# Channel network on tokens in expert order: first block prepared beside the last expert tiles, outputs written by indirect rows

## The diff under test

The routing stage computes for each token, besides its place in the padded order, its rank in expert order without padding. GpSimd scatters a card of four integers for each token (padded place, probability, token number, zero) into a DRAM list at the token's rank, in 20 indirect transfers; SyncE reads three columns of the list back. The channel blocks then take the tokens by rank. The first block needs only rows of the first 10 tiles (`FIRST_TILES`), so GpSimd gathers it ahead of the split of the first channel matrix, and it is normalised and transposed within the last three steps of the expert loop. GpSimd writes the results by indirect rows. SyncE loads the weights of expert 2 ahead of the second part of the sorted rows' stores. Both splits of the second channel matrix on VectorE, and one on ScalarE, lie inside the first channel block. Buffers are laid out anew for this.

```diff
 # SyncE
-            sp.wait_ge(s_pos, 1)
...
-            for b in range(B):
-                sp.dma_start(pd[b, 0:BODY, :]...).then_inc(s_posd, 16)
...
             for t in range(2, 2 + RING):
                 keep_rows(t)
-            sp.wait_ge(s_posd, 32 * B)
-            for o in range(2):
-                sp.dma_start(pos_t[:, o, :], ...).then_inc(s_post, 16)
+            for half in range(2):
+                sp.wait_ge(w_sp[half], 2)
+                load_expert(2, half)
             for t in range(2 + RING, MT):
                 keep_rows(t)
-            with sp.Fori(2, E) as e:
+            sp.wait_ge(s_card, 16 * TT)
+            for o in range(3):
+                sp.dma_start(by_rank[:, o, :], rank_dram.rearrange("(t p) o -> p t o", p=P)[:, :, o]).then_inc(s_post, 16)
+            with sp.Fori(3, E) as e:
...
 # GpSimd
             for t in range(2 + RING, MT):
                 gather_rows(t)
             pool.wait_ge(s_plan, 1)
+            pool.wait_ge(s_rank, 1)
+            for t in range(TT):
+                rows = P if t % NJ < NJ - 1 else TAIL
+                pool.indirect_dma_start(rank_dram, bass.IndirectOffsetOnAxis(rank_i[0:rows, t:t + 1].bitcast(U32), 0),
+                                        card[0:rows, t, :], None).then_inc(s_card, 16)
...
-            split_later(E, 0)
-            pool.wait_ge(m_st[0], 16 * (MT // 2 + 1))
-            pool.wait_ge(m_st[1], 16 * (MT // 2))
-            pool.wait_ge(s_post, 32)
...
+            pool.wait_ge(s_post, 48)
+            for r in range(RING):
+                pool.wait_ge(s_rs[r], 16 * len(range(2 + r, MT, RING)))
+            for par in range(2):
+                pool.wait_ge(m_st[par], 16 * len(range(par, FIRST_TILES, 2)))
             gather(0)
+            split_later(E, 0)
+            pool.wait_ge(m_st[0], 16 * (MT // 2 + 1))
+            pool.wait_ge(m_st[1], 16 * (MT // 2))
             gather(1)
             for b in range(NB):
-                if b >= 2:
-                    pool.wait_ge(c_st[b % 2], (b // 2) * 16 * TB)
-                    gather(b)
+                for j in range(TB):
+                    t = b * TB + j
+                    pool.wait_ge(c_o, t + 1)
+                    pool.indirect_dma_start(out_r, bass.IndirectOffsetOnAxis(by_rank[:, 2, t:t + 1].bitcast(U32), 0),
+                                            xm[b % 2][:, j, :], None).then_inc(c_st[b % 2], 16)
+                if b + 2 < NB:
+                    pool.wait_ge(c_st[b % 2], (b // 2 + 1) * 16 * TB)
+                    gather(b + 2)
...
 # TensorE, one step of the expert loop
                 if more:
                     rows_transposed(t + 1, 1 - par)
+                elif has_tile:
+                    transposed_at(0, 0, 0)
+                else:
+                    transposed_at(0, 0, 2)
                 if has_prev:
                     second_product(t - 1)
+                if has_tile and not more:
+                    transposed_at(0, 0, 1)
...
-            pe.wait_ge(m_y, MT)
-            for j in range(TB):
-                transposed_at(0, j % 2, j)
             blocks(pe, block_mlp)
...
 # ScalarE, inside block_mlp
                     activation(hTc[:, f, 0, :], ...).then_inc(c_relu, 1)
+                    if f == 1 and isinstance(b, int) and b == 0:
+                        split_w_ch2(1)
...
 # VectorE, routing
+            each = counted3[:, :, TT - 1]
+            link(dve.tensor_tensor_scan(rank_end[:, :], ...))
...
+            dve.tensor_tensor(rank_i[:, :], best[:, :], code[:, :], ALU.subtract).then_inc(s_rank, 1)
...
 # VectorE, one step of the expert loop
+                ending = isinstance(t, int) and t == MT - 2
+                if ending:
+                    dve.wait_ge(s_post, 48)
...
+                    moments(0, 0)
                 if has_tile:
                     dve.wait_ge(m_h, t * 2 + 3)
...
                 if more:
                     take_rows(t + 1, 1 - par)
+                elif has_tile:
+                    take_normalised(0, 0, 0)
+                    normalise(0, 1, 0, 0)
+                else:
+                    take_normalised(0, 2, 0)
...
+                if has_tile and not more:
+                    take_normalised(0, 1, 0)
+                    normalise(0, 2, 0, 0)
...
+                if ending:
+                    reciprocals(0)
+                    normalise(0, 0, 0, 0)
...
 # VectorE, inside block_mlp
-                    if isinstance(b, int) and b == 0 and f == 2:
-                        split_w_ch2(1)
+                    if isinstance(b, int) and b == 0 and f in (2, 4):
+                        split_w_ch2(f // 2 - 1)
```

More of the change, by code:

```diff
@@ L61, in build @@
     ys_dram = nc.dram_tensor("y_sorted", (MT * P, D), F32).ap()
-    pos_dram = nc.dram_tensor("pos_list", (N, 2), I32).ap()
+    rank_dram = nc.dram_tensor("rank_list", (N, 4), I32).ap()
     keep = ExitStack()
@@ L90, in build @@
         eps_var = sb(keep, "eps_var", [P, 1])
-        pos_t = sb(keep, "pos_t", [P, 2, N // P], I32)
+        card = sb(keep, "card", [P, TT, 4], I32)
+        rank_i = sb(keep, "rank_i", [P, TT], I32)
+        by_rank = sb(keep, "by_rank", [P, 3, N // P], I32)
+        from_row = sb(keep, "from_row", [P, MT], I32)
+        tile_expert = sb(keep, "tile_expert", [1, MT], I32)
+        tile_end = sb(keep, "tile_end", [1, E], I32)
+        stats = sb(keep, "stats", [P, TB, nc.vector.BN_STATS_DIM])
+        mv = sb(keep, "mv", [P, TB, nc.vector.BN_AGGR_DIM])
+        rstd = sb(keep, "rstd", [P, TB])
         prob2 = sb(keep, "prob2", [P, N // P])
-        ZONE = 11200
+        LOW = (2 + 2) * D
+        MID = (RING + 1) * D + 2 * KC * P
+        ZONE = LOW + MID + 2 * KC * P + FE + 2 * FEC * P
         lower = ExitStack()
@@ L125, in build @@
         route = ExitStack()
-        sb(route, "slots_and_rows", [P, 4 * SET + (2 + RING) * D])
+        sb(route, "slots_and_rows", [P, 4 * SET + LOW + RING * D])
         wg = sb(route, "wg", [P, KC, E + 1])
@@ L164, in build @@
         in_lane = sb(route, "in_lane", [P, TT, P], F16)
+        rank_end = sb(route, "rank_end", [P, E])
+        skipped = sb(route, "skipped", [P, E])
         sb(route, "route_end", [P, 1])
         route.close()
+        assert 5200 <= ZONE - LOW - RING * D
+        early = ExitStack()
+        sb(early, "slots_and_first_rows", [P, 4 * SET + 2 * D])
+        ones = sb(early, "ones", [P, P], F16)
+        before = sb(early, "before", [P, P], F16)
+        codeT = sb(early, "codeT", [B, NJ * P])
+        lane = sb(early, "lane", [P, P], F16)
+        tile_no = sb(early, "tile_no", [P, MT])
+        early.close()
+        assert 3 * P // 2 + NJ * P + MT <= 2 * D
         exp_ = ExitStack()
@@ L171, in build @@
         xg = sb(exp_, "xg", [P, 2, D])
+        y_sb = sb(exp_, "y_sb", [P, 2, D])
         ring = sb(exp_, "ring", [P, RING, D])
-        xT = sb(exp_, "xT", [P, 2, 2, KC, P], F32R)
+        sb(exp_, "route_only", [P, D])
+        xT1 = sb(exp_, "xT1", [P, 2, KC, P], F32R)
+        xT0 = sb(exp_, "xT0", [P, 2, KC, P], F32R)
         h_sb = sb(exp_, "h_sb", [P, FE])
         hT = sb(exp_, "hT", [P, 2, FEC, P], F32R)
[L176 to L180, removed]
+        xT = [xT0, xT1]
         exp_.close()
-        assert (2 + RING) * D + 4 * KC * P + FE + 2 * FEC * P + 2 * D + 100 <= ZONE
         chan = ExitStack()
         sb(chan, "slots_in_use", [P, 4 * SET])
-        xm = sb(chan, "xm", [P, 2, TB, D])
-        xn = sb(chan, "xn", [P, 2, D])
+        assert TB * D + D == LOW and TB * D + D + 2 * KC * TB * P == MID
+        xm1 = sb(chan, "xm1", [P, TB, D])
+        xn1 = sb(chan, "xn1", [P, D])
+        xm0 = sb(chan, "xm0", [P, TB, D])
+        xn0 = sb(chan, "xn0", [P, D])
         xnT = sb(chan, "xnT", [P, 2, KC, TB * P], F32R)
[L190 to L193, removed]
         hTc = sb(chan, "hTc", [P, FCC, 2, TB * P], F32R)
-        BELOW = (ZONE - (2 * TB * D + 2 * D + 2 * KC * TB * P + 64)) // (2 * TB * P)
+        xm, xn = [xm0, xm1], [xn0, xn1]
+        BELOW = (ZONE - LOW - MID) // (2 * TB * P)
         chan.close()
@@ L268, in build @@
         c_w = sem("c_w")
-        c_g0 = [sem(f"c_g0_{j}") for j in range(TB)]
         c_g = [sem("c_g0"), sem("c_g1")]
+        s_rank = sem("s_rank")
+        s_card = sem("s_card")
         c_p2 = sem("c_p2")
@@ L328, in tiles @@
             body(MT, 1, False, True, False)
+        FIRST_TILES = ((TB * P - 1) + (E - 1) * (P - 1)) // P + 1
         def blocks(eng, body):
@@ L444, in _ @@
                     load_half(half, w[half * rows:(half + 1) * rows, :].rearrange("(c p) f -> p c f", p=P))
-            def store(b, par):
-                for j in range(TB):
[L448 to L454, removed]
         @block.gpsimd
@@ L483, in _ @@
                           allow_small_or_imprecise_dtypes=True).then_inc(s_rconst, 1)
+            pool.iota(card[:, :, 2], [[S, B], [P, NJ]], base=0, channel_multiplier=1).then_inc(s_rconst, 1)
+            pool.memset(card[:, :, 3], 0).then_inc(s_rconst, 1)
```

(141 more changed lines are left out.)

54 lines of the change are left out of this document (1 added, 53 removed).

## What the kernel has to compute

```python
# attention: q, k, v are (4, 8, 576, 64)
scores = scale * np.matmul(q, k.transpose(0, 1, 3, 2))
thresh = np.max(scores, axis=-1, keepdims=True) - tau
scores = np.where(scores >= thresh, scores, -1000000000.0)
attn = softmax(scores); x = np.matmul(attn, v)         # then (4, 576, 512): 2304 tokens of 512
# experts: E = 8, w1 (8, 512, 1024), w2 (8, 1024, 512)
fresh_e = int(np.argmax(logits[b, s]))
e = fresh_e if s == 0 or local_gate[b, s] < 0.5 else prev_e
h = np.maximum(x[b, s] @ w1[e], 0.0)
out[b, s] = p[e] * (h @ w2[e])
# channel network: w_ch1 (512, 2048), w_ch2 (2048, 512)
mu = np.mean(x, axis=-1, keepdims=True)
var = np.mean((x - mu) ** 2, axis=-1, keepdims=True)
xn = (x - mu) / np.sqrt(var + 1e-06) * g_ln
ch = np.maximum(xn @ w_ch1, 0.0) @ w_ch2
return (x + ch).astype(np.float32)
```

## The kernel as it stood

| what | value |
|---|---|
| time, median of 3 runs | 1194.56 us (1193.23 to 1194.91) |
| profiled execution, its own time | 1192.66 us |
| profiled execution, its span | 1190.9 us |
| PE busy in the span | 1119.0 us (94%) |
| DVE / ACT / POOL busy | 518.9 (44%) / 416.5 (35%) / 369.3 us (31%) |
| POOL busy from 500.2 to 677.0 us | 175.93 of 176.80 us |
| PE waiting for POOL's split weights (L540), 400 us to the end | 4.3 us, once |
| last VectorE step of the chain of waits | starts at 1187.50 us, 0.75 us long |
| 69 us of a channel block, 846 to 915 us | PE busy 69.00 us, granted clock 1.00 |

### Profiler output for the unedited kernel

How to read it: one execution, slowest core, us unless ns; L and a number is a source line. 1 busy time by engine, 2 the same in 40 slices (tenths; PEclk the granted TensorE clock), 3 DMA queues, 4 the chain that set the end, 5 groups by cost and what they waited for, 6 DMA issues and landing times.

```text
span 1190.9 us, 20510 instructions
## 1 busy us (share of the span) xinstructions
PE 1119.0 (94%) x6836; PEld 1006.8 (85%) x6837; DVE 518.9 (44%) x1151; ACT 416.5 (35%) x821; POOL 369.3 (31%) x313
## 2 busy tenths in 40 slices
PE   4999999999999839999999899599999999999998
PEld 4999999999999828888888688498998989899897
DVE  5777777777777542222222222262221403122120
ACT  4767777677776611112111111231110202111010
POOL 1222222200000048399999998100000000000000
PEclk9999999999999959999999899889999999999999
DMA  8222232223223246934455423400101001010000
GB/s 230 57 56 50 67 72 59 50 50 73 66 59 116 76 117 187 349 124 177 176 180 190 176 106 110 138 1 10 45 1 39 15 18 35 9 44 9 18 1 26
DMA packets 110145, 100.66 MB, mean 85 GB/s; under 512 B 69856, under 2 KB 79072, under 8 KB 109600
## 3 DMA queue, kind: packets, MB, share of 16 engines
q1 hardware_dynamic: 98560, 76.06, 20.9%
q0 software_dynamic: 3440, 11.27, 3.4%
q10 hardware_dynamic: 8112, 12.88, 3.2%
HBM read 73.44 MB, written 22.04 MB: 80 GB/s over the span
## 4 chain that ended last, share of the span: by engine, by line
PE 81%; issue 5%; POOL 4%; ACT 3%; DVE 2%; DMA 1%; POOLq 0%; DVEq 0%
PE pvo L648 12%; PE scores L865 6%; PE scores L866 6%; PE scores L867 6%; PE ptr L635 5%; PE scores L625 3%; PE scores L795 3%; PE scores L796 3%; PE scores L797 3%; POOL w_hl L537 3%; PE scores L626 3%; PE pvo L796 3%; PE bankx L795 3%; PE pvo L795 3%; PE bankx L797 3%
## 5 line engine op out<-in xcount | busy, mean ns | idle before, releaser
L648 PE MATMUL pvo<-v_raw,pT 128*128 128x64 f32 (+1 forms) x1440 | 183.7, 275 | 8.6 <-ACT x_pair L941 7.8
L648 PEld LDWEIGHTS pvo<-v_raw,pT 128*128 128x128 f32 x1440 | 171.8, 191 | 22.0 <-issue 20.3
L1114 DVE SCALAR_TENSOR_TENSOR p_sb<-scores,thr,e_sb 128x576 f32<-128x576 f32 x144 | 117.8, 818 | 75.0 <-ACT e_sb L916 72.7
L1073 ACT ACTIVATE hTc<-scores 128x384 fp32r<-128x384 f32 x96 | 47.2, 492 | 262.9 <-PE scores L867 262.9
L865 PE MATMUL scores<-xnT,w_hl 128*128 128x384 f32 x384 | 129.2, 336 | 1.5 <-DVE xnT L1358 1.5
L477 POOL TENSOR_TENSOR thr<-neg_tau,negm 128x1 f32<-128x1 f32 x144 | 27.3, 190 | 331.4 <-DVE negm L1105 331.4
L866 PE MATMUL scores<-xnT,w_hl 128*128 128x384 f32 x384 | 129.0, 336 | 0.0
L867 PE MATMUL scores<-xnT,w_hl 128*128 128x384 f32 x384 | 128.9, 336 | 0.0
L916 ACT ACTIVATE e_sb<-scores,negm 128x576 f32<-128x576 f32 x144 | 106.9, 743 | 56.3 <-DVE negm L1105 53.6
L540 POOL TENSOR_TENSOR w_hl<-w_raw,w_hl 128x4096 fp32r<-128x4096 f32 x14 | 126.2, 9015 | 1.1
L921 ACT COPY pT<-ptr 128x640 f32<-128x640 f32 x144 | 99.6, 692 | 59.4 <-PE ptr L635 58.6
(11 more groups left out here) (202 smaller groups left out, 2102.6 us busy)
## 6 DMA issues: line engine op xcount, KB each, us to landing
w_raw<-in_moe_w SPq DMA_DIRECT2D x16, 2048.0 KB, 8.7
w_raw<-in_moe_w_ch SPq DMA_DIRECT2D x4, 2048.0 KB, 8.9
y_sorted<-y_sb ACTq DMA_DIRECT2D x25, 256.0 KB, 2.1
x_sorted<-ring SPq DMA_DIRECT2D x23, 256.0 KB, 4.7
xg<-x_sorted ACTq DMA_DIRECT2D x23, 256.0 KB, 2.9
q1T<-q1T SPq DMA_DIRECT2D x32, 144.0 KB, 2.4
out<-xm SPq DMA_DIRECT2D x18, 256.0 KB, 2.0
q_raw<-in_q SPq DMA_DIRECT2D x32, 128.0 KB, 2.4
```

The lines of the kernel that those rows point to most:

```text
L648: mm = pe.matmul(pvo[:, 0:width], pT[:, (par + i) % 2, c, :], v_raw[:, par, c, heads, :].rearrange("p h d -> p (h d)"), start=(c == 0), st ...
L1114: dve.scalar_tensor_tensor(p_sb[:, i % 3, 0:S].rearrange("p (a c) -> p a c", **two), scores[:, (par + i) % 2, :, 0:HALF], thr[:, m:m + 1], ...
```

## A guess before measuring

TensorE was taken to bound the channel network, GpSimd's weight splits the start of expert 7. Gains of 18.7 us less 11 less 2 were given as 5.5 us gained, about 1189 us; range 1182 to 1197.

## Measured

| | before | after |
|---|---|---|
| time, median | 1194.68 us (1192.25 to 1194.93) | 1200.35 us (1199.32 to 1200.67) |
| profiled execution, its own time | 1192.66 us | 1200.63 us |
| its span | 1190.9 us | 1198.7 us |
| PE busy in the span | 1119.0 us (94%) | 1121.8 us (94%) |
| DVE / ACT / POOL busy | 518.9 / 416.5 / 369.3 us | 529.1 / 415.0 / 406.4 us |

The account below looks back on a forecast made before the run.

Parts of the forecast that it names:

- the entry into the channel network: Store, gather and layer norm in series between last expert product and first channel product; removing them gains 16.9 us.
- 1.8 us of clock: Channel network's start at granted clock 0.66 over 5.4 us; an unbroken TensorE should mostly keep the 1.8 us lost.
- GpSimd's delay: Ahead of GpSimd's weight splits: 20 scatters, about 24 us, less a used-up wait, plus later gathers; loss 11 us.
- the wait for expert 2's weights: GpSimd's 15.68 us wait before its splits; used up by earlier loading, leaving 8 to 9 us of delay.
- the gathers ahead: GpSimd's gathers before the scatters; may come 2 to 3 us later, their ring's stores queuing behind the earlier load.
- The last output through GpSimd: End of the kernel: the last output leaves through GpSimd instead of SyncE, a loss of about 1 us.
- The first block pressed by the split of the second channel matrix: First channel block: the split of the second channel matrix presses it, a loss of about 1 us.
- The strongest way to the other side: Ring's stores held longer, scatters 1.6 us each, GpSimd starting 21 us late; about 1199 us; chance of slower 0.15.

## Review

### Why the prediction was wrong

The prediction was a gain of 5.5 us, to 1189 us (its terms add up to 5.7); the kernel became 5.7 us slower. **The main cause of the loss is that the change gives GpSimd, the engine that sets the pace of the expert stage, 20 more transfers to issue, and in two further places makes the critical path wait for GpSimd. The change takes 16.9 us out of the entry into the channel network, and these three cost 13.2, about 8 and 7.5 us.** The first was forecast nearly right. The second was not forecast at all, and the third at about 1 us. In the profiles a further 1.8 us of clock and 5.3 us of a faster matmul pace come back, and the rest are small terms.

- *GpSimd's delay, forecast at 11 us.* The mechanism was right and the size slightly low. The 20 scatters held GpSimd for 25 us (forecast as 24, though 20 times 1.25 us are 25), and 15.7 us were won back from the wait for expert 2's weights, as forecast; but the gathers ahead ended 3.8 us later instead of 2 to 3. Expert 7 started 13.2 us later (690.50 us against 677.33). With the scatters taken off GpSimd, and the cards stored by SyncE in the order of the tokens, the kernel took 1176.26 us instead of 1200.35, though the gathers ended as late. This shows that GpSimd's issue time, and not the transfers, was the price.

- *The entry into the channel network, forecast as 16.9 us gained and 1.8 us of clock.* This step failed. The gap of 16.9 us is gone, the first channel product follows the last expert product without a pause. But from expert 7's start to there only 6.2 us were gained. The forecast put the layer norm "beside the last tiles" as if it were free. It stood on VectorE in front of the tile's rectified half, and GpSimd was splitting the channel weights at that time. Two VectorE products of 18 and 3 elements a partition, with both operands in SBUF, took 4.73 and 6.70 us instead of 0.17 and 0.16, each until the GpSimd split beside it was over. TensorE waited 4.0 us and then ran at a granted clock of 0.51 over 6.1 us, some 3 us lost. With these products rewritten so that none reads two tensors from SBUF, and GpSimd's work unchanged, the kernel took 1192.52 us, 7.8 us less. The Trainium skill states this in SBUF — State Buffer, section "Who interferes with whom": a VectorE instruction with two SBUF inputs contends with a GpSimd instruction that reads SBUF; the same page's "Summary: rules for kernel authors" says that the second of the two to issue is blocked until the first finishes. The trace agrees: 6.70 us against 0.16, ending within 0.02 us of GpSimd's split. The rest of the missing gain is mostly two things. Three groups of transposes, 0.44 us each, now stand on TensorE between expert products. And TensorE's clock fell a second time, to 0.50 over 3.4 us in the last tile's second product, about 1.7 us lost. So the 1.8 us of clock that the channel network's start did gain were lost again just ahead of it. In the kernel that differs only by the shift of one buffer, with the same two waits of TensorE ahead of it, the clock did not fall there, so the cause of this second fall is open.

- *The last output through GpSimd, forecast at about 1 us.* This term was mis-sized: it was 7.5 us. The write itself lands about 1 us later, but GpSimd closes its program with a drain, an instruction of 6.68 us that here started only after that write had landed, and the closing semaphores of all engines came after it, at 1198.5 us and later. In the kernel before the drain took 8.00 us at 1055 us, where it cost nothing. With only the last three output tiles written as plain rows by SyncE, so that GpSimd's drain fell at 1125.7 us, the kernel took 1192.47 us instead of 1200.35. The drain's row was there in the trace before; the forecast priced the write and left out what closes the engine that makes it.

- *The first block pressed by the split of the second channel matrix, forecast at about 1 us.* It was hardly seen. From the first channel product to the last step of the first output tile the time fell from 47.3 to 45.6 us; the better clock and the faster pace account for about 2.1 us, so at most some 0.4 us were lost (an estimate from these rows). The channel network as a whole was 6.7 us shorter. Most of that is a gain nobody forecast. Each matmul of the second channel product follows the last after 227 ns instead of 233, which over 48 matmuls a tile and 18 tiles is about 5.3 us. The cause is where the hidden buffer lies (the stationary operand of that product): shifted by 160 bytes, back to its old offset from the weights, it has 233 ns again, and the kernel took 1204.07 us. Without this by-product the change would have been slower still.

- *The strongest way to the other side* was named as a start of GpSimd 21 us late, from a longer wait of the ring's stores and scatters of 1.6 us, and a time of about 1199 us. The scatters took 1.27 us from one to the next, and the delay was 13.4 us. That the time came out so near is luck: the side was right and the mechanism was not.

### What to carry to other kernels

Before work is moved beside a busy stage, ask of every engine that gets it what it will then stand behind, even for instructions of 0.2 us. Here VectorE products of two SBUF tensors stood still until GpSimd instructions of 7 to 9 us were over, while three one-element products of a tensor and a scalar took 0.46 us beside such a split, and ScalarE's scale took over another. An engine with no idle time left is the wrong place for small transfers, whatever they save elsewhere. And look at the closing instructions of each engine: the one that takes long to close should have its last work well ahead of the end.

### What was not expected of the hardware

- GpSimd's closing drain took 6.68 us after 81 indirect transfers, 6.44 after 78 and 5.05 after 61, about 0.08 us for each in these three kernels. In the kernel before it took 8.00 us after 43, so their number alone doesn't set it; what does is open.
- The pace of fp32r matmuls of 512 columns depended on the address of the stationary operand: 227 ns with the hidden buffer a multiple of 512 bytes away from the weights, 233 ns with it 160 bytes off. The kernel before and the shifted one have the same offset and the same pace. Other offsets were not tried, and whether the distance from the weights counts or the buffer's own address is not shown.
- A VectorE normalisation with one SBUF tensor and two scalars, 128 by 512, took 1.41 us beside a GpSimd split and 0.55 us otherwise. It ended 0.28 us after that split. So a product of two tensors is not the only form that is held up.
- The same two waits of TensorE, 0.99 and 0.90 us, were followed by a granted clock of 0.50 in the changed kernel and of 1.00 in the one with the buffer shifted.
